# Attention's steps gathered into fewer bunches over four PSUM banks, and the tiles' maxima placed later

### What does this kernel compute?

```python
# attention: B, H, S, D = 4, 8, 768, 48
for t in range(S):
    new_re = ar * S_re - ai * S_im
    new_im = ar * S_im + ai * S_re
    S_re, S_im = (new_re + kv, new_im)           # kv = outer product of k[t] and v[t]
    y[:, :, t] = einsum(q[:, :, t], S_re)
# feed-forward: 3072 tokens, 384 -> 2048 -> 384
h = x @ w_in
g = where(h >= 1, h, where(h <= -1, 0, (h + 1) ** 2 / 4))
x2 = g @ w_out
# experts: 8 of 384 -> 1024 -> 384, weighted by P, which exp and 8 rounds of scaling make of x2 @ w_gate
out += P[:, e:e+1] * (maximum(x2 @ w1[e], 0) @ w2[e])
```

### What does the change do?

The 13 steps become functions with semaphores of their own, over four banks: p to tokens in banks 0 and 1, 1/p in 2 and 3, q and k by channels in 0 to 3 at one go, scores in 0 and 1, y in 2, the state's sum in 3, y by channels in 2. From unit 2 on y by channels is issued ahead of the next unit's transposes of p. `hb` moves to banks 4 and 5; the three accumulators, 256 columns each, share banks 6 and 7. The first matmul into bank 6 of every group of eight tiles is one with a row of zeros over all 512 columns. ScalarE's and VectorE's passes over the accumulators take two operations in place of three. Their orders are rearranged: `g_max` of a unit's last tile moves to the next unit, and each `g_max` stands just ahead of other work. At the first expert the gate's products stand behind one more product, and the wait for `x2l_done` with them.

```diff
-        att, hb, accb = bank[0:3], bank[3:5], bank[5:8]
+        att, hb = bank[0:4], bank[4:6]
+        acc1 = bank[6:8]
+        accb = [acc1[n // 2][:, n % 2 * GW:(n % 2 + 1) * GW] for n in range(KT)]
...
+        def x_waits(u):
+            return 2 <= u < UNITS - 1
...
 # TensorE
+            def q_and_k(u):
+                pe.wait_ge(q_mul, 2 * u + 2)
...
+                by_channels(qt, qt_there, 0)
+                pe.wait_ge(k_mul, 2 * u + 2)
+                pe.wait_ge(bound_done, u + 1)
+                by_channels(kt, kt_there, 2)
...
+                    if m == 0 and n == 0:
+                        pe.matmul(acc1[0][:].rearrange("p (a t) -> p a t", t=128), nought[:],
+                                  nought[:].unsqueeze(1).to_broadcast([1, 4, 128]), start=True, stop=False)
...
-            STEPS_AT = [(), (0, 1), (2, 3), (4, 5), (6, 7), (8, 9), (10, 11), (12,)]
...
-                for s in range(4):
-                    t = 4 * (u - 2) + s - 1
-                    for i in (11, 10) if u < 2 and s == 3 else STEPS_AT[2 * s]:
-                        att_step(u, i)
-                    if t >= 0:
-                        mm_in(t)
-                    if s == 0 and u % 2 and u >= 5:
-                        gate(u // 2 - 2)
-                    for i in STEPS_AT[2 * s + 1]:
-                        att_step(u, i)
-                    if t >= LAG:
-                        mm_out(t - LAG)
+                t = 4 * (u - 2) - 1
+                if u % 2 and u >= 5:
+                    gate(u // 2 - 2)
+                if x_waits(u - 1):
+                    x_by_channels(u - 1)
+                p_by_tokens(u)
+                tile_in(t)
+                inverse_by_tokens(u)
+                tile_out(t - LAG)
+                q_and_k(u)
+                tile_in(t + 1)
+                tile_out(t + 1 - LAG)
+                scores(u)
+                tile_in(t + 2)
+                tile_out(t + 2 - LAG)
+                if u < 2:
+                    state_sum(u)
+                    y_sum(u)
+                else:
+                    y_sum(u)
+                    state_sum(u)
+                tile_in(t + 3)
+                if not x_waits(u):
+                    x_by_channels(u)
+                tile_out(t + 3 - LAG)
...
 # VectorE, a unit from 2 on
+                by_q(u)
+                if x_waits(u - 1):
+                    x_lo(u - 1)
                 if not even and u >= 5:
                     gate_out(u // 2 - 2)
...
+                tile_max(t - 1)
+                if scans:
+                    blocks(pair, BLOCKS_AHEAD, BLOCKS_AHEAD + 1)
+                by_k(u)
+                tile_lo(t - 1)
...
```

More of the change, by code:

```diff
@@ L65 @@
 TB = 8
+BLOCKS_AHEAD = 2
 G = 12
@@ L237, in build @@
         y_checked = sem("y_checked")
-        step_done = sem("step_done")
-        dve_ev, act_ev = sem("dve_ev"), sem("act_ev")
+        p_there, i_there, qt_there, kt_there = (sem(n) for n in ("p_there", "i_there", "qt_there", "kt_there"))
+        s_there, y_there, st_there, x_there = (sem(n) for n in ("s_there", "y_there", "st_there", "x_there"))
+        q_mul, k_mul, at_done, state_done, xl_done = (sem(n) for n in ("q_mul", "k_mul", "at_done", "state_done", "xl_done"))
+        qs_done, ks_done, y_done, xh_done = (sem(n) for n in ("qs_done", "ks_done", "y_done", "xh_done"))
         h_full, w_done, u_done, sq_done = sem("h_full"), sem("w_done"), sem("u_done"), sem("sq_done")
@@ L679, in x2_hi, with tile_hi, tile_sq @@
                 act.wait_ge(out1_done, (c + 1) * TILES)
-                for n in range(KT):
+                for n in range(X2P):
+                    k_, _ = x2_part(c, n)
                     if c:
-                        act.wait_ge(x2_stored[n], 32 * c)
+                        for k in range(KT)[k_]:
+                            act.wait_ge(x2_stored[k], 32 * c)
                         act.wait_ge(lg_done, c)
-                    act.activation(x2h_s[:, n], accb[n][:, 0:GW], ACT.Copy).then_inc(x2h_done, 1)
+                    act.activation(x2h_s[:, k_], acc1[n][:, 0:(k_.stop - k_.start) * GW]
+                                   .rearrange("p (k t) -> p k t", t=GW), ACT.Copy).then_inc(x2h_done, 1)
+            def tile_hi(t):
+                if t >= 0:
+                    g_hi(t)
+            def tile_sq(t):
+                if t >= 0:
+                    g_sq(t)
             def unit(u):
                 even = u % 2 == 0
-                moe = u >= 2
                 t = 4 * (u - 2) - 1
-                if u > 2:
-                    g_hi(t - 1)
-                    g_sq(t)
+                more, scales = u + 1 < UNITS, u + 3 < UNITS
+                if x_waits(u - 1):
+                    x_hi(u - 1)
+                tile_hi(t - 1)
+                tile_sq(t)
+                if u < 4:
+                    first_hi(SPLIT_AT[2 * u], SPLIT_AT[2 * u + 1])
                 stacks(u, 0)
+                stacks(u, 1)
                 if even:
                     p_sq(u + 1)
[L696 to L702, removed]
+                tile_hi(t)
+                tile_sq(t + 1)
                 if even:
                     p_root(u + 1)
[L705 to L709, removed]
+                    if scales:
+                        scale_sq(u + 3)
+                tile_hi(t + 1)
+                tile_sq(t + 2)
                 if u < 4:
@@ L713, in unit @@
                     scale_root(3)
-                y_out(u)
+                if not even and scales:
+                    scale_sq(u + 3)
                 if even and u >= 4:
                     x2_hi(u // 2 - 2)
[L717 to L720, removed]
+                tile_hi(t + 2)
+                if even and u and scales:
                     scale_root(u + 3)
-                x_hi(u)
-                if not even and u + 1 < UNITS:
+                y_out(u)
+                if not even and more:
                     p_sq(u + 1)
-                    if u + 3 < UNITS:
-                        scale_sq(u + 3)
+                if not x_waits(u):
+                    x_hi(u)
+                if not even and more:
                     p_root(u + 1)
-                    if u + 3 < UNITS:
-                        scale_root(u + 3)
+                tile_sq(t + 3)
+                if not even and scales:
+                    scale_root(u + 3)
             act.preload_act_table_set("natural_log_exp_and_others")
@@ L996, in bound, with by_q @@
             def bound(u):
-                dve.wait_ge(step_done, u * STEPS + 6)
+                dve.wait_ge(i_there, 2 * u + 1)
                 dve.tensor_reduce(r_sum[0:1, u:u + 1], att[2][0:1, DM:DM + KT + 1], AX.X, ALU.add).then_inc(bound_done, 1)
-            def by_qk(u, half, parts=(0, 1)):
-                dst, src = ((qt, qb), (kt, kb))[half]
+            def by_q(u):
+                dve.wait_ge(q_in, 16 * (u + 1))
+                for n in range(2):
+                    dve.wait_ge(p_there, 2 * u + n + 1)
+                    dve.tensor_tensor(qt[:, :, n], att[n][:, 0:DM].rearrange("p (h d) -> p h d", h=H),
+                                      qb[:].rearrange("p (h d) -> p h d", h=H), ALU.mult).then_inc(q_mul, 1)
@@ L1002, in by_qk, with by_k @@
+            def by_k(u, parts=(0, 1)):
+                dve.wait_ge(k_in, 16 * (u + 1))
                 for n in parts:
-                    i = 4 * half + n
-                    if i == 5:
+                    if n == 0:
                         bound(u)
[L1006 to L1009, removed]
+                    dve.wait_ge(i_there, 2 * u + n + 1)
+                    dve.tensor_tensor(kt[:, :, n], att[2 + n][:, 0:DM].rearrange("p (h d) -> p h d", h=H),
+                                      kb[:].rearrange("p (h d) -> p h d", h=H), ALU.mult).then_inc(k_mul, 1)
@@ L1017, in state_add @@
             def state_add(u):
                 b = u % B
-                dve.wait_ge(step_done, u * STEPS + 12)
-                dve.tensor_tensor(state[0:96, b, 0:DM], att[2][0:96, 0:DM], state[0:96, b, 0:DM], ALU.add).then_inc(dve_ev, 1)
+                dve.wait_ge(st_there, u + 1)
+                dve.wait_ge(y_there, u + 1)
+                dve.tensor_tensor(state[0:96, b, 0:DM], att[3][0:96, 0:DM], state[0:96, b, 0:DM], ALU.add)\
+                   .then_inc(state_done, 1)
             def x_lo(u):
-                dve.wait_ge(act_ev, u * ACT_EV + 6)
+                dve.wait_ge(xh_done, u + 1)
@@ L1037, in x2_lo @@
             def x2_lo(c):
-                for n in range(KT):
-                    dve.wait_ge(x2h_done, KT * c + n + 1)
-                    dve.tensor_tensor(x2l_s[:, n], accb[n][:, 0:GW], x2h_s[:, n].bitcast(F32), ALU.subtract)\
+                for n in range(X2P):
+                    k_, count = x2_part(c, n)
+                    dve.wait_ge(x2h_done, count)
+                    dve.tensor_tensor(x2l_s[:, k_], acc1[n][:, 0:(k_.stop - k_.start) * GW]
```

(149 more changed lines are left out.)

151 lines of the change are left out of this document (45 added, 106 removed).

### Where does the old version spend its time?

One profiled execution on the slowest core, in us unless ns is written; L12 is line 12 of the kernel. 1 busy time (PEld: TensorE's weight loads), 2 busy tenths in 40 slices (PEclk: granted clock), 3 DMA queues, 4 the chain that ended last, 5 costly groups with the idle time before them and its releaser, 6 DMA issues.

```text
span 2346.5 us, 38102 instructions
## 1 busy us (share of the span) xinstructions
PE 2239.0 (95%) x13723; PEld 2083.5 (89%) x13723; DVE 1763.4 (75%) x3093; ACT 994.9 (42%) x1677; POOL 505.1 (22%) x331
## 2 busy tenths in 40 slices
PE   3799999999999989999999999999999999999999
PEld 2799999999999879999998899899898899999998
DVE  7898888888873777777677777676777777776775
ACT  3455555555554433334433334333343333343332
POOL 0000000000000323233222233232332233332232
PEclk9799999999999999999999999999999999999999
DMA  4211111111112131111111121111011211111111
GB/s 128 71 34 51 50 49 49 49 49 49 49 38 96 41 108 55 46 36 54 54 54 54 62 100 55 54 54 54 27 54 55 81 54 34 48 54 54 54 54 28
DMA packets 70736, 131.42 MB, mean 56 GB/s; under 512 B 5512, under 2 KB 36488, under 8 KB 70536
## 3 DMA queue, kind: packets, MB, share of 16 engines
q1 hardware_dynamic: 70536, 129.14, 17.1%
HBM read 114.96 MB, written 14.16 MB: 55 GB/s over the span
## 4 chain that ended last, share of the span: by engine, by line
PE 63%; DVE 15%; issue 12%; ACT 6%; POOL 3%; DMA 0%; DVEq 0%; SPq 0%; POOLq 0%; ACTq 0%
PE bank L1473 10%; PE bank L1474 10%; PE bank L1475 10%; PE bank L1618 8%; PE bank L1620 8%; PE bank L1619 8%; PE bank L1459 2%; POOL h_l L581 2%; PE bank L1460 2%; PE bank L1464 1%; DVE tmp L897 1%; POOL w_l L567 1%; ACT ubuf L668 1%; ACT ubuf L670 1%; PE bank L1454 1%
## 5 line engine op out<-in xcount | busy, mean ns | idle before, releaser
L1618 PE MATMUL bank<-w_h,h_h 128*128 128x384 f32 x1536 | 516.4, 336 | 12.0 <-DVE acc L1290 6.8
L1620 PE MATMUL bank<-w_h,h_l 128*128 128x384 f32 x1536 | 514.1, 335 | 0.0
L1619 PE MATMUL bank<-w_l,h_h 128*128 128x384 f32 x1536 | 514.1, 335 | 0.0
L581 POOL TENSOR_TENSOR h_l<-u_s,h_h 128x512 fp32r<-128x512 f32 x192 | 245.0, 1297 | 977.9 <-ACT h_h L801 977.9
L1473 PE MATMUL bank<-x_h,w_h 128*128 128x512 f32 x1056 | 414.9, 393 | 2.9 <-DVE u_s L1264 2.9
L1474 PE MATMUL bank<-x_l,w_h 128*128 128x512 f32 x1056 | 414.4, 392 | 0.0
L1475 PE MATMUL bank<-x_h,w_l 128*128 128x512 f32 x1056 | 413.5, 392 | 0.0
L1290 DVE SCALAR_TENSOR_TENSOR acc<-bank,prob,acc 128x384 f32<-128x384 f32 x352 | 214.3, 612 | 172.5 <-PE bank L1620 170.1
L1618 PEld LDWEIGHTS bank<-w_h,h_h 128*128 128x128 f32 x1536 | 288.8, 188 | 18.9 <-DVE acc L1290 9.7
L1619 PEld LDWEIGHTS bank<-w_l,h_h 128*128 128x128 f32 x1536 | 289.0, 188 | 2.0
L1620 PEld LDWEIGHTS bank<-w_h,h_l 128*128 128x128 f32 x1536 | 288.8, 188 | 0.0
(11 more groups left out here) (174 smaller groups left out, 4167.7 us busy)
## 6 DMA issues: line engine op xcount, KB each, us to landing
stage<-w_ SPq DMA_DIRECT2D x48, 768.0 KB, 6.6
w_raw<-w_ SPq DMA_DIRECT2D x96, 384.0 KB, 3.7
qb<-q_in_ SPq DMA_DIRECT2D x24, 192.0 KB
kb<-k_in_ SPq DMA_DIRECT2D x24, 192.0 KB
vb<-v_in_ SPq DMA_DIRECT2D x24, 192.0 KB
x_hi<-x2h_s SPq DMA_DIRECT2D x36, 128.0 KB, 1.8
x_lo<-x2l_s SPq DMA_DIRECT2D x36, 128.0 KB, 1.8
x_h<-x_hi SPq DMA_DIRECT2D x3, 1536.0 KB, 11.2
```

The source lines that it names most:

```text
L581: pool.tensor_tensor(tiles_of(h_l, name), group_sum(name), tiles_of(h_h, name).bitcast(F32), ALU.subtract).then_inc(hl_done, 1)
L1618: pe.matmul(dst, h_h[:, f, t_], w2h[:, fw], start=n == 0, stop=False)
L1619: pe.matmul(dst, h_h[:, f, t_], w2l[:, fw], start=False, stop=False)
L1620: mm = pe.matmul(dst, h_l[:, f, t_], w2h[:, fw], start=False, stop=n == 3)
```

### What were the times without the change?

| what | us |
|---|---|
| median of 3 runs | 2348.39 |
| the profiled execution's own time | 2348.33 |
| its span | 2346.5 |
| TensorE (PE) busy | 2239.0 (95%) |
| VectorE (DVE) busy | 1763.4 (75%) |
| ScalarE (ACT) busy | 994.9 (42%) |
| GpSimd (POOL) busy | 505.1 (22%) |

### Did it help?

The kernel now needs 0.93% less time.

The kernel after took 2326.91 us (median of 4 runs, 2323.77 to 2329.58), the kernel before beside it 2348.57 us (4 runs). The ratio is 0.9907, interval 0.989 to 0.9925: 21.7 us less. The profiled execution of after is the fastest of its runs, so its span, 2322.0 us against 2346.5, differs by 24.5 us.

The account below looks back on a forecast made before the run. TensorE was taken to bound the kernel over the first 753 us or so, once the pipeline is full. 14 + 3.5 - 2.7 + 1, about 16 us less, gave 2333 us, range 2322 to 2349.

Parts of the forecast that it names:

- TensorE bounds the stage, and only its waits can be won: First 753 us: TensorE, busy 96.7 us of 100 at full clock, bounds; only its idle time and instruction surroundings can be won.
- Some 14 us of TensorE's waits go: Attention: two thirds of 21 us of waits ahead of q's products, k's and masked scores go, 14 us.
- Maxima: VectorE, ahead of tile_in: with y's low part and k's products, 22 units could wait 1 us more; near 2368 us, slower 0.12.
- Seven bunches become five, 3.5 us: TensorE's bunches per unit in attention: 44 fewer changes to fp32r, 0.20 us against 0.12, save 3.5 us.
- The twelve matmuls of zeros, 2.7 us: TensorE's added matmuls of zeros over 512 columns: about 0.22 us each, 2.7 us lost.
- A wait of 4.2 us at the first expert is partly covered, 1 us: First expert: the one product put before the 4.2 us wait partly covers it, 1 us won.
- The first units keep VectorE's pace: First three units: VectorE sets the pace and still will, so about 10 us of TensorE's waits there stay.
- The experts stay as they are: The experts, two thirds of the span: no change in time.

### Why was the prediction right in its number and wrong in its reason?

The main cause of the 21.7 us is that TensorE waits less for products of VectorE and GpSimd, because VectorE comes to them sooner. In the two profiled executions, 24.5 us apart, 12.8 arise in the steady part of attention (units 5 to 22); there TensorE's waits, shown and hidden, fell from 24.2 to 7.3 us, and from 180 to 680 us VectorE's own waits for ScalarE's square at the tiles' maxima fell from 29.0 to 0.5 us. A further 6.6 us arise in the experts, from a cause that stays open (last section), and some 6 ahead of the steady part.

The later places of the maxima are what inside the new kernel can be shown to carry gain: with three of the four put early again it took 2342.4 us against 2326.9, with the fourth and its squares put back 2406.8, of which some 23 us are TensorE's granted clock (a mean of 0.96 in the steady part against 1.00, an estimate). They gain only together with TensorE's new order: that order with the old VectorE and ScalarE orders took 2446.8 us, and the one arrangement of later maxima that was run on TensorE's old order took 2346.5, the same as before (2347.8). Nor do early maxima always cost TensorE time: with three early, q's transposes ahead of 1/p's and y's behind the last tile_in, VectorE still stood 15.6 us for the squares, yet the steady part took 511.7 us, as after. The gain belongs to the pair of orders. How it divides further between banks, tiles and the rest of VectorE's order isn't settled.

- **TensorE bounds the stage, and only its waits can be won.** Right: its busy share from 200 to 300 us rose from 96.7 to 98.4 of 100, all at full clock. In the first units it isn't at full clock: the mean granted clock up to unit 5 is 0.89 before and 0.91 after.
- **Some 14 us of TensorE's waits go.** Right in size: from 100 to 730 us the shown waits fell from 24.5 to 11.4. (I had put 10 us of them in the first three units; the trace has 12.8 there.) Wrong in reason, and this is the step that failed: I had them go because "1/p's transposes and a whole tile stand between the making of q's products and their use". With q's transposes moved back ahead of 1/p's, so that only half a tile's work (one tile_in) stands between, the kernel took 2324.3 us, not more. The products were late because VectorE came late to them: ahead of those it made at 357.6 us in the trace of before it had stood still 3.1 us for ScalarE, and with the maxima put early again waits came back.
- **Maxima.** I named them only among what might delay the next tile_in, 1 us a unit. That delay didn't come: no wait ahead of tile_in stands in the list of after. What they do decide is when 1/p and the masked scores are ready: 15.5 us for three of them, 79.9 us for the fourth with its squares.
- **Seven bunches become five, 3.5 us.** About right: 36 fewer changes in 18 units at 0.086 us make 3.1. It isn't where the gain is, since the kernel with six bunches (y's transposes put back) took 2321.5 us.
- **The twelve matmuls of zeros, 2.7 us.** Mis-sized. Each costs 0.63 us, 7.5 in all. Timeline of TensorE after:

```profile
338.61 0.28 PE L1549 MATMUL bank<-xh,w_in_l 128*128 128x256 f32 x1
338.81 0.50 PE L1576 MATMUL bank<-nought 1*128 1x512 f32 x1
339.24 0.39 PE L1547 MATMUL bank<-g_h,w_out_h 128*128 128x256 f32 x1
339.47 0.28 PE L1548 MATMUL bank<-g_l,w_out_h 128*128 128x256 f32 x1
```

  From 338.61 to 339.47 are 0.86 us where two intervals of 0.117 would do. The Trainium skill (PSUM — Partial Sum Buffer, The four PSUM rules) says that a matmul that opens an accumulation clears the marks of what has been written in its whole bank. No run here shows it; it fits that, with two accumulators in one bank, the change opens them with one matmul over all 512 columns.
- **A wait of 4.2 us at the first expert is partly covered, 1 us.** Misread. Line 1473 is a helper's, and that wait (start 748.75) stood ahead of the last group's first `mm_out`, 35 us before the experts. It isn't covered: in the kernel after it is 4.8 us, at the matmul with zeros.
- **The first units keep VectorE's pace.** Partly wrong: 2.8 us were won by unit 2. Two waits of p's transposes for y's low part, 3.45 and 3.41 us, are gone, since y by channels now lies in a bank that p doesn't use; 1/p, which does use it, waits 2.97 us for it once. That the bank is the reason isn't shown: with q's transposes ahead of 1/p's and the same banks, unit 2 began at 80.7 us, as before (80.2, against 77.4 after).
- **The experts stay as they are.** Wrong: 6.6 us of the 24.5 in the profiled executions are theirs, and 5.8 of them come back in every kernel with TensorE's new order.

The sum, 16 us, was within a third of the 21.7, with one term far too kind (the zeros, by 4.8 us), one misread (1 us) and one missing (the experts' 6.6 us). That the forecast of 2333 us came near was in part luck, since these errors partly cancel.

### What carries over to other kernels?

When the bounding engine waits for products of another, look at what that engine itself waited for just before: an instruction that waits for a third engine, in an in-order queue, delays everything behind it. Put such an instruction behind work that is ready, and at the start of the next round rather than ahead of the round's last chain. Two engines' orders can gain together where one alone costs 100 us and a part of the other alone is worth nothing, so undo a change by both its halves before crediting one. And read the granted clock of a run that got much slower: part of its loss can be the clock's and not the waits'.

### What did the runs show of the hardware that wasn't expected?

The experts' code differs only in the place of the gate's products and in its banks, yet from the first expert product to the end of the span the two kernels with TensorE's old order took 1563.0 us (before) and 1564.4 (later maxima alone), and the seven with the new one 1556.4 to 1559.0 (after 1556.4). Most of it lies in one stretch. From the 1101st to the 1501st of the experts' matmuls before took 239.6 us and later maxima alone 239.2, and each of the seven others 233.8, whatever its orders on VectorE and ScalarE: 5.8 us of the 6.6, at full clock. Busy time from 700 to 900 us behind the first expert product, before:

```profile
1483.50:1683.50 200.00, 196.16 (x991) 177.01 (x990) 139.59 (x204) 72.42 (x117) 56.46 (x37) 1.00 0.15 48
```

After:

```profile
1465.60:1665.60 200.00, 200.00 (x1025) 183.36 (x1024) 144.75 (x211) 77.76 (x125) 59.68 (x39) 1.00 0.15 48
```

Two instructions of VectorE, each the first of a group of experts' work, come late there. VectorE's timeline before, then after:

```profile
1513.37 0.69 DVE L1264 TENSOR_TENSOR u_s<-bank,p_s 128x512 f32<-128x512 f32 x1 [7.76 <-PE bank L1475]
...
1642.32 0.69 DVE L1264 TENSOR_TENSOR u_s<-bank,p_s 128x512 f32<-128x512 f32 x1 [6.08 <-PE bank L1475]
```

```profile
1489.62 0.69 DVE L1330 TENSOR_TENSOR u_s<-bank,p_s 128x512 f32<-128x512 f32 x1 [2.81 <-PE bank L1549]
...
1616.30 0.69 DVE L1330 TENSOR_TENSOR u_s<-bank,p_s 128x512 f32<-128x512 f32 x1 [2.61 <-issue]
```

Before, ScalarE had written `p_s` by 1506.37, and VectorE read it at 1513.37; TensorE waits 2.9 us behind the two late instructions, by the waits that the profile shows. The semaphores explain no such lateness, and its cause is open. The Trainium skill (Runtime: NRT & Kernel Launch, Instruction fetch mechanics) says that a taken branch to code outside the loaded window holds an engine until that code is fetched. No run here shows that this is the cause; it would fit that the two instructions stand where a loop of the experts turns over. VectorE's order in attention isn't it, since the new TensorE order with VectorE's old one has the 233.8 us too.
